# Attention over pairs of batches on 128 partitions, in nine chunks a pair

### What does this kernel compute?

```python
q_s = softmax(q, axis=-1)                 # per row, over the 64 columns
k_s = softmax(k, axis=2)                  # per column, over the 576 rows of a batch and head
kv  = einsum('bhsd,bhse->bhde', k_s, v)
x   = einsum('bhsd,bhde->bhse', q_s, kv)  # -> 4608 rows of 512
# stage B: rows with x @ w_skip > 0 choose an expert by argmax(x @ w_gate), others pass
#   x += gate * (relu(x @ w1[e]) @ w2[e])          8 experts, 512 -> 1024 -> 512
# stage C: every row chooses an expert by argmax(norm(x) @ norm(emb).T / tau)
#   out = gate * (relu(x @ w1[e]) @ w2[e])
```

### Which lines change?

The attention takes two batches (a pair) at a time, on all 128 partitions. Each batch gives four chunks of 128 rows, and its last 64 rows share a ninth, mixed chunk, in which either batch has 64 partitions. The maxima of k over a partition's rows are taken by folding with elementwise maxima in place of a strided reduction. The diagonal matrix and the matmul with ones are replaced by a transposition whose input is a column of maxima read with stride zero. The exponential of q is taken after its transposition, as the copy out of PSUM; the differences of k go into another tile than the one they come from. The router's logits are computed for each chunk, with the chunk's rows stationary and the router's 17 columns moving, so that they need no copy and no transposition back. The heads' columns in the value tile carry a column of ones each. All loops over batches are unrolled. The load of the first expert's weights is issued after the second pair's loads, and GpSimd's split of half of them follows the other attention work of GpSimd, but for the last scatter. The token order within a partition follows the new layout.

```diff
--- before.py
+++ after.py
-J = 6
-PT = S // J
+G = 9
+SUP = B // 2
...
+        MAIN = (slice(0, 4), slice(5, 9))
+        SIDE = (slice(0, 64), slice(64, P))
+        EK_MAIN = (slice(0, 4), slice(6, 10))
+        EK_MIXED = (4, 5)
+        KV_CHUNKS = (((0, 0), (1, 1), (2, 2), (3, 3), (4, 4)), ((5, 4), (6, 5), (7, 6), (8, 7), (9, 8)))
...
+            def load_k(b):
+                x = b % 2
+                sp.dma_start(kb[:, :, MAIN[x], :].rearrange("p h j d -> p h (j d)"), main_rows(k, b)
+                             ).then_inc(s[f"k_in{x}"], 16)
+                sp.dma_start(kb[SIDE[x], :, 4, :], mixed_rows(k, b)).then_inc(s[f"k_in{x}"], 16)
+            def load_q(n):
+                for x in range(2):
+                    sp.dma_start(qb[:, :, MAIN[x], :].rearrange("p h j d -> p h (j d)"), main_rows(q, 2 * n + x)
+                                 ).then_inc(s["q_in"], 16)
+                    sp.dma_start(qb[SIDE[x], :, 4, :], mixed_rows(q, 2 * n + x)).then_inc(s["q_in"], 16)
+            def load_v(n):
+                for x in range(2):
+                    sp.dma_start(vaug[SIDE[x], 4, :, 0:DH], mixed_rows(v, 2 * n + x)).then_inc(s["v_in"], 16)
+                for x in range(2):
+                    for h in range(H):
+                        sp.dma_start(vaug[:, MAIN[x], h, 0:DH],
+                                     v[2 * n + x, h, 0:4 * P, :].rearrange("(p j) d -> p j d", j=4)).then_inc(s["v_in"], 16)
+            load_k(0)
+            load_q(0)
+            load_k(1)
+            load_v(0)
+            for n in range(1, SUP):
+                sp.wait_ge(s["ksub"], 2 * n - 1)
+                load_k(2 * n)
+                sp.wait_ge(s["ksub"], 2 * n)
+                load_k(2 * n + 1)
+                sp.wait_ge(s["qsub"], G * n)
+                load_q(n)
+                sp.wait_ge(s["kv"], 2 * n)
+                load_v(n)
+                if n == 1:
+                    for c in range(NCH):
+                        w_load(sp, 0, c, w_first)
...
+            def subtract_qmax(n, j):
+                if j == 0:
+                    pool.wait_ge(s["qmax"], n + 1)
+                if n > 0:
+                    pool.wait_ge(s["tq"], G * (n - 1) + j + 1)
+                pool.tensor_tensor(qs[:, j, :, :], qb[:, :, j, :], qmax[:, :, j:j + 1].to_broadcast([P, H, DH]),
+                                   ALU.subtract).then_inc(s["qsub"], 1)
...
+            for n in range(SUP):
+                if n > 0:
+                    scatter(n - 1)
+                if n < SUP - 1:
+                    for j in range(G):
+                        subtract_qmax(n + 1, j)
...
+            pool.wait_ge(s["ksub"], B)
+            pool.wait_ge(s["qsub"], G * SUP)
+            for i in range(KC * F // SPAN):
+                split0(i)
...
+                main = ek[:, EK_MAIN[x], :, :].rearrange("p j h d -> p (j h d)")
+                nc.scalar.activation(main, main, ACT.Exp)
+                side = ek[SIDE[x], EK_MIXED[x], :, :].rearrange("p h d -> p (h d)")
+                nc.scalar.activation(side, side, ACT.Exp).then_inc(s["ek"], 1)
...
+            def q_part(n, j):
+                g = G * n + j
+                act.wait_ge(s["tq"], g + 1)
+                if g >= 2:
+                    act.wait_ge(s["mm"], g - 1)
+                raw = ps[:, 4, :].rearrange("p (r t) -> p r t", t=P)
+                if j == 4:
+                    nc.scalar.activation(eqTm[:, 0, :, 0:64], raw[:, :, 0:64], ACT.Exp)
+                    nc.scalar.activation(eqTm[:, 1, :, 64:P], raw[:, :, 64:P], ACT.Exp).then_inc(s["eqT"], 1)
+                else:
+                    nc.scalar.activation(eqT[:, (j % 5) % 2, :, :], raw, ACT.Exp).then_inc(s["eqT"], 1)
...
+                                            kpart[:, b % 2, 2 * r:2 * r + 2, :].rearrange("p a d -> p (a d)"),
+                                            ident[:, :])
                 i.then_inc(s["kT"], 1)
             def k_max_rows(b):
-                pe.wait_ge(s["kdiag"], b + 1)
-                nc.tensor.matmul(ps[0:PT, 7, :], ones[:, 0:PT], kdiag[:, :, :].rearrange("p r c -> p (r c)"),
-                                 start=True, stop=True).then_inc(s["kbc"], 1)
-            def kv(b, bank):
...
+                for r in pairs:
+                    for n, (slot, g) in enumerate(KV_CHUNKS[b % 2]):
+                        i = nc.tensor.matmul(kv_ps[:, r, 0:2 * (DH + 1)],
+                                             ek[:, slot, 2 * r:2 * r + 2, :].rearrange("p h d -> p (h d)"),
+                                             vaug[:, g, 2 * r:2 * r + 2, :].rearrange("p h d -> p (h d)"),
+                                             start=(n == 0), stop=(n == 4))
+                if pairs[-1] == PAIRS - 1:
                     i.then_inc(s["kv"], 1)
...
+            def q_T(n, j):
+                g = G * n + j
+                pe.wait_ge(s["qsub"], g + 1)
+                if g > 0:
+                    pe.wait_ge(s["eqT"], g)
+                for r in range(PAIRS):
+                    i = nc.tensor.transpose(ps[:, 4, r * P:(r + 1) * P], qs[:, j, 2 * r:2 * r + 2, :].rearrange("p h d -> p (h d)"),
+                                            ident[:, :])
...
+            def mm(n, j):
+                g = G * n + j
+                if g == 0:
+                    pe.wait_ge(s["ksub"], 2)
+                if g == 1:
+                    pe.wait_ge(s["router"], 1)
+                pe.wait_ge(s["kvn"], 2 * n + (1 if j < 4 else 2))
+                pe.wait_ge(s["eqT"], g + 1)
+                if g >= 2:
+                    pe.wait_ge(s["xev"], g - 1)
+                if j == 4:
+                    parts = ((eqTm[:, 0, :, :], 0), (eqTm[:, 1, :, :], 1))
+                else:
+                    parts = ((eqT[:, (j % 5) % 2, :, :], j // 5),)
+                for r in range(PAIRS):
+                    for i, (rows_of, x) in enumerate(parts):
+                        ins = nc.tensor.matmul(ps[:, 2 * (g % 2) + r // 2, 130 * (r % 2):130 * (r % 2) + 130],
+                                               rows_of[:, r, :], kvn[:, x, r, :], start=(i == 0), stop=(i == len(parts) - 1))
+                ins.then_inc(s["mm"], 1)
...
+            q_T(0, 0)
+            k_max_T(1)
+            k_max_rows(1)
+            kv(0, (0, 1, 2))
+            kv(0, (3,))
+            for n in range(SUP):
+                last = n == SUP - 1
+                for j in range(G):
+                    if j < G - 1:
+                        q_T(n, j + 1)
+                    elif not last:
+                        q_T(n + 1, 0)
+                    mm(n, j)
+                    if j == 0:
+                        kv(2 * n + 1, (0, 1, 2))
+                        kv(2 * n + 1, (3,))
+                    else:
+                        x_T(n, j - 1)
+                    if j == 1:
+                        if n > 0:
+                            ranks(n - 1)
+                        if not last:
+                            k_max_T(2 * n + 2)
+                    if j == 2 and not last:
+                        k_max_rows(2 * n + 2)
...
+            def k_fold(b):
+                x = b % 2
+                dve.wait_ge(s[f"k_in{x}"], 32 * (b // 2 + 1))
+                rows_of = kb[:, :, MAIN[x], :]
+                st.then(dve.tensor_tensor(t1[:, :, :, :], rows_of[:, :, 0:2, :], rows_of[:, :, 2:4, :], ALU.max))
             def k_partial(b):
-                dve.wait_ge(s["k_in"], 16 * (b + 1))
-                dve.wait_ge(s["kT"], b)
-                dve.tensor_reduce(kpart[:, :, :], kb[:, :, :, :].rearrange("p h j d -> p h d j"), AX,
+                x = b % 2
+                if b >= 2:
+                    dve.wait_ge(s["kT"], b - 1)
+                st.then(dve.tensor_tensor(kpart[:, x, :, :], t1[:, :, 0, :], t1[:, :, 1, :], ALU.max))
+                dve.tensor_tensor(kpart[SIDE[x], x, :, :], kpart[SIDE[x], x, :, :], kb[SIDE[x], :, 4, :],
                                   ALU.max).then_inc(s["kpart"], 1)
...
             def k_subtract(b):
+                x = b % 2
                 dve.wait_ge(s["kbc"], b + 1)
-                dve.wait_ge(s["kpart"], b + 1)
-                rows_of = ps[0:PT, 7, :].rearrange("p (h d) -> p h d", d=DH)
-                dve.tensor_tensor(kb[:, :, :, :], kb[:, :, :, :],
-                                  rows_of.unsqueeze(2).to_broadcast([PT, H, J, DH]),
+                if b >= 2:
+                    dve.wait_ge(s["kv"], b - 1)
+                rows_of = ps[:, k_bank(b), :].rearrange("p (h d) -> p h d", d=DH)
+                dve.tensor_tensor(ek[:, EK_MAIN[x], :, :].rearrange("p j h d -> p h j d"), kb[:, :, MAIN[x], :],
+                                  rows_of.unsqueeze(2).to_broadcast([P, H, 4, DH]), ALU.subtract)
+                dve.tensor_tensor(ek[SIDE[x], EK_MIXED[x], :, :], kb[SIDE[x], :, 4, :], rows_of[SIDE[x], :, :],
                                   ALU.subtract).then_inc(s["ksub"], 1)
-            def q_max(b):
```

(168 more changed lines are left out.)

496 lines of the change are left out of this document (201 added, 295 removed).

### What did one profiled run look like?

How to read it: one execution, slowest core, us unless ns; L and a number is a source line. 1 busy time by engine, 2 the same in 40 slices (tenths; PEclk the granted TensorE clock), 3 DMA queues, 4 the chain that set the end, 5 groups by cost and what they waited for, 6 DMA issues and landing times.

```text
span 1253.2 us, 26460 instructions
## 1 busy us (share of the span) xinstructions
PE 1107.5 (88%) x5958; PEld 926.0 (74%) x5959; DVE 667.2 (53%) x1908; ACT 460.3 (37%) x797; POOL 222.6 (18%) x305
## 2 busy tenths in 40 slices
PE   2678877768399799999999994999999999999997
PEld 1657666657178688888888873888888888888886
DVE  5686767876555685758575554522333343224432
ACT  2343344435153554444353331422424242224421
POOL 3213343333500110101011000100010101000110
PEclk9897868889699899999999996999999999999999
DMA  9665654441373352524234102521243434123440
GB/s 262 116 112 137 152 138 102 105 107 45 111 281 115 120 207 85 193 74 160 88 115 141 50 25 77 192 76 67 95 173 108 158 120 149 50 84 117 172 168 30
DMA packets 97449, 152.94 MB, mean 122 GB/s; under 512 B 44743, under 2 KB 57031, under 8 KB 97424
## 3 DMA queue, kind: packets, MB, share of 16 engines
q1 hardware_dynamic: 73632, 72.01, 22.0%
q0 software_dynamic: 22576, 80.62, 18.4%
q10 hardware_dynamic: 1216, 0.04, 0.1%
HBM read 122.86 MB, written 30.83 MB: 123 GB/s over the span
## 4 chain that ended last, share of the span: by engine, by line
PE 78%; DVE 13%; issue 6%; DMA 2%; DVEq 0%; POOL 0%; SPq 0%; ACT 0%; POOLq 0%; ACTq 0%
PE ps L1147 29%; PE ps L1165 29%; PE ps L482 5%; PE ps L1177 4%; DVE kpart L632 3%; PE ps L1140 2%; DVE w_high_place L651 2%; PE ps L1194 2%; PE ps L514 2%; DVE xb L690 1%; PE ps L1186 1%; PE ps L524 1%; DMA xa<-rows 1%; PE ps L535 1%; DMA w_high_place<-in_k 1%
## 5 line engine op out<-in xcount | busy, mean ns | idle before, releaser
L1165 PE MATMUL ps<-wts,hs 128*128 x1608 | 402.5, 399 | 1.7 <-DVE outb L1280 1.6
L1147 PE MATMUL ps<-wts,xs 128*128 x1608 | 383.4, 395 | 12.3 <-DVE wts L1253 7.2
L1147 PEld LDWEIGHTS ps<-wts,xs 128*128 128x128 f32 x1608 | 306.6, 191 | 78.2 <-issue 13.9
L1165 PEld LDWEIGHTS ps<-wts,hs 128*128 128x128 f32 x1608 | 292.2, 188 | 60.2 <-issue 2.6
L1258 DVE TENSOR_TENSOR xs<-ps,xs 128x512 fp32r<-128x512 f32 x69 | 47.7, 691 | 232.3 <-ACT xs L1065 232.3
L1103 ACT ACTIVATE hr<-ps 128x512 f32<-128x512 f32 x134 | 80.1, 598 | 232.2 <-PE ps L1147 228.3
L1072 ACT CAST hs<-ps 128x512 fp32r<-128x512 f32 x134 | 78.2, 585 | 212.8 <-PE ps L1165 146.0
L1264 DVE TENSOR_TENSOR hs<-ps,hs 128x512 fp32r<-128x512 f32 x134 | 91.8, 686 | 115.2 <-ACT hs L1072 107.4
L250 POOL DMA_DIRECT2D stage<-in_w x52 | 39.3, 756 | 388.3 <-DVE wts L1253 371.9
L1253 DVE TENSOR_TENSOR wts<-stage,wts 128x2048 f32 x48 | 107.5, 2283 | 0.0
L1058 ACT CAST wts<-stage 128x2048 f32 x48 | 89.1, 1908 | 0.5 <-issue 0.2
(11 more groups left out here) (190 smaller groups left out, 1120.4 us busy)
## 6 DMA issues: line engine op xcount, KB each, us to landing
stage<-in_w POOLq DMA_DIRECT2D x52, 1024.0 KB, 7.6
xa<-rows SPq DMA_DIRECT2D x69, 256.0 KB, 2.7
xring<-rows SPq DMA_DIRECT2D x67, 258.0 KB, 2.9
w_high_place<-in_k SPq DMA_DIRECT2D x8, 1152.0 KB, 7.6
w_low_place<-in_q SPq DMA_DIRECT2D x8, 1152.0 KB
vaug<-in_v SPq DMA_DIRECT2D x64, 144.0 KB, 4.2
stage<-in_w SPq DMA_DIRECT2D x4, 1024.0 KB, 9.2
rows<-padrow SPq DMA_DIRECT2D x14, 258.0 KB, 4.3
```

Source lines behind the costliest of these rows:

```text
L1147: i = nc.tensor.matmul(ps[:, 1 + half, :], xs[:, a, c, :], wts[:, bass.ds(x & 1, 1), w, c * F + half * 512:c * F + half * 512 + 512].rearr ...
L1165: i = nc.tensor.matmul(ps[:, 5, :], hs[:, a, c, :], wts[:, bass.ds(x & 1, 1), w, KC * F + c * D:KC * F + (c + 1) * D].rearrange("p o n -> ...
```

### How long did it take before?

| | |
|---|---|
| time, median of 3 runs | 1253.76 us (1252.38 to 1254.53) |
| the profiled execution: its time / its span | 1254.76 us / 1253.2 us |
| PE busy in the span | 1107.5 us (88%), 5958 instructions |
| DVE busy | 667.2 us (53%) |
| ACT busy | 460.3 us (37%) |
| POOL busy | 222.6 us (18%) |
| mean granted TensorE clock, share of full | 0.938 |
| last index of the attention's rows computed (start of L752, eighth time) | 324.4 us |

### What did the forecast say?

TensorE was taken as the limit, with VectorE nearly full too: 22 us saved a pair x 3.3 pairs = 73 us, against some 8 us at the start and 3 us at the scatter, net about 62 us less: 1190 us, between 1163 and 1228.

### Did it help?

Run time went down by 4.5%.

The changed kernel takes 1195.64 us, median of 4 runs (1193.7 to 1197.08), against 1253.07 us beside it: ratio 0.9545, 95% interval 0.952 to 0.957, 57.4 us less. The profiled execution took 1197.08 us, its span is 1195.3 us.

A forecast was written before the change was run, and what follows sets the result against it.

The forecast's parts named there:

- The length of a pair: Attention: two batches from kv to kv should take 52 to 56 us against 76.
- TensorE as the limit: Attention: TensorE sets the pair's pace, with 15% less work, about 27 us of a batch's 32, and few waits left.
- VectorE's work: Attention: VectorE's 31 us a batch become 23 to 24, by the fold, smaller maxima and outputs, and fewer small calls.
- The keys' preparation ahead of need: Attention: the key preparation runs ahead of the batch that needs it; no size of its own given.
- The fold at 2.7 us: Key maxima on VectorE: the strided reduction of 5.39 us a batch becomes three elementwise maxima of some 2.7 us.
- The start: First batch's kv, at 27.38 us before, must wait for the values of two batches, some 8 us later.
- The scatter: End of the attention: the last scatter sends nine chunks, not six, some 3 us more.
- The strongest way to the other side: Attention chunks: a chain through shared single buffers sets 8.5 us each, pair stays 76 us, 1262 us total; slower 0.07.

### Why was the prediction right, and the steps that missed?

The prediction said 1190 us, 1163 to 1228, faster; measured were 1195.6 us, 57.4 us less than before.

**The main cause.** The kernel is faster mainly because VectorE has less to do for two batches, 37.7 us against 56.2, and TensorE waits for it and then runs at a lower clock; fewer matmuls are the smaller part. The fold of the key maxima is one third of it: put alone into the kernel before it brought 18.5 us, and taken out of the changed kernel it cost 20.1 us. Most of the rest is fewer instructions by the full 128 partitions. With 7.3 us of VectorE work a pair repeated, the changed kernel lost 26.9 us; with the number of matmuls and transpositions of two batches restored, 11.5 us; with both, 35.6 us. On 96 partitions the parts that need no pairs (unrolling, fold, stride-zero transposition, logits with the rows stationary) brought 19.5 us together, so the pairs add 37.9 us net: about 52 us in the batches, less 13.8 us that they lose at the start and at the last scatter. The 35.6 us that came back with both are two thirds of the 52.

What makes up the last third isn't shown. The run with both put back 7.3 of some 17.7 us of VectorE work, and no run put back the ScalarE work that the change saves, 9 us a pair, 5.5 us of it by taking q's exponential as the copy out of PSUM (2.75 us a batch before). In two pairs of the changed kernel TensorE waits 15.4 us for these exponentials and 11.1 us for VectorE, so ScalarE may have a share.

**The length of a pair: right, but by two errors that cancel.** 52 to 56 us for two batches were forecast in place of 76. From kv to kv it is 54.9 us on average (164.8 us for three), and the batches in all bring 53.7 + 16.9 = 70.6 us, where 73 were forecast. But the forecast filled the pair with 54 us of TensorE's work and few waits. In the two middle pairs TensorE was busy for 42.5 us and idle for 13.4 us. That the sum came out was luck.

**TensorE as the limit: wrong, and this is the step that failed.** The forecast took TensorE for the engine that sets the pair, with 15% less work, 27 us of a batch's 32, and few waits left. TensorE was busy for 30 us a batch before and 20 to 22 us after, with 339 instructions a pair in place of 381. Its busy time fell by 29%, but the work in it by 20% (an estimate, busy time times granted clock: 47.3 us in two batches before, 38 us after); the rest is the clock, 0.79 before and 0.94 and 0.85 after. TensorE is idle in the new pair for 13 of 55 us, almost as long as before (16 of 76). Giving it back 57 instructions a pair made it busy for 3.6 us more, because the granted clock rose from 0.94 and 0.85 to 0.97 and 0.94, and cost 11.5 us in the kernel. Extra VectorE work did the reverse: the pair became 9.0 us longer for 7.3 us of it, and 5.5 of the 9.0 us are TensorE's own 340 instructions, which took 48.0 us in place of 42.5, the clock falling to 0.82. The forecast had no term for the clock.

The Trainium skill, in "TensorE: Matmul & The Clock Gate", section "What's actually happening", says that the array runs at 2.4 GHz or at half of that by how busy it was just before. The traces agree: with the logits' matmuls moved behind the key maxima, eight matmuls after a hole of 4.74 us took 1.94 us at a granted clock of 0.50, and in the order of the kernel before 1.06 us at 1.00.

What a microsecond of VectorE work is worth on this path depends on where it stands. At the key maxima the fold spared VectorE some 13 us in the kernel before and brought 18.5 us, and some 10 us in the changed kernel and was worth 20.1 us. Repeated outputs of chunks, maxima of q and norms, 29 us in all, cost 26.9 us.

**VectorE's work: forecast too high at both ends.** 31 us a batch were to become 23 to 24. It was 28.1 us a batch before (56.2 us in two; the 31 us are those of a stretch of 40 us, longer than a batch) and 18.9 us after.

**The keys' preparation ahead of need: wrong.** It does run ahead of the batch that needs it, and the forecast left few waits for it; it is still on the path. Without the fold the changed kernel loses 20.1 us for 2.7 us of VectorE work a pair, about as much as the kernel before gains by the fold, and TensorE's waits for the key maxima in two pairs grow from 6.2 to 12.9 us. The key maxima's instructions stand in VectorE's fixed order between the chunks' outputs, and TensorE's next transposition waits for them in its own.

**The fold at 2.7 us: too low.** It takes 3.3 us, because its second and third step last 1.43 us each while GpSimd subtracts q's maxima, and 0.69 us while it doesn't:

```profile
129.03 1.21 DVE L641 TENSOR_TENSOR t<-kb 128x1024 f32<-128x1024 f32 x1
129.20 4.90 POOL L327 TENSOR_TENSOR qs<-qb,qmax 128x512 f32<-128x512 f32 x3 [1.20 <-DVE qmax L679]
130.28 1.43 DVE L647 TENSOR_TENSOR kpart<-t 128x512 f32<-128x512 f32 x1
131.74 1.43 DVE L648 TENSOR_TENSOR kpart<-kpart,kb 64x512 f32<-64x512 f32 x1
...
160.90 0.69 DVE L647 TENSOR_TENSOR kpart<-t 128x512 f32<-128x512 f32 x1
161.63 0.68 DVE L648 TENSOR_TENSOR kpart<-kpart,kb 64x512 f32<-64x512 f32 x1
```

This is the timeline of the changed kernel (start us, us, engine, what); DVE is VectorE, POOL is GpSimd. The Trainium skill, in "SBUF — State Buffer", section "SBUF: two separate sides", says that a VectorE operation with two SBUF inputs and a GpSimd operation that reads SBUF hold a shared port pair in turn, each for a whole instruction. The trace agrees in that one 0.69 us step becomes 1.43 us beside a GpSimd instruction of 1.06 us.

**The start: right in size (9.4 us, 8 forecast), by luck.** The forecast had the first kv wait for the values of two batches. In the timeline of the changed kernel it waits for something else:

```profile
17.04 12.66 SPq L287 DMA_DIRECT2D vaug<-in_v  x16
...
36.01 0.69 DVE L670 TENSOR_TENSOR ek<-kb,ps 64x512 f32<-64x512 f32 x1
...
36.75 7.62 PE L492 MATMUL ps<-vaug,ek 128*128 128x130 f32 x40 [3.08 <-DVE ek L670]
```

The last load of values was issued by 29.7 us. The kernel lets the first kv (L492) start only after the keys of both batches have been subtracted, and it starts at 36.75 us, when VectorE ends the second batch's subtraction (L670, 36.01 + 0.69 = 36.70 us). VectorE began that batch's fold only at 26.5 us, after q's maxima and the norms of the expert embeddings.

**The scatter: right, a little short.** From the last indices to stage B it takes 22.8 us and not 18.4, 4.4 us more for nine scatters in place of six (3 forecast).

**The logits with the rows stationary, the stride-zero transposition and the unrolling: about nothing together.** With the fold they bring 19.5 us on 96 partitions (12 to 23 by its interval), the fold alone 18.5. With the logits' matmuls placed behind the key maxima the same four parts brought 0.0 us; in the old place ahead of them, 19.5 us. The stride-zero transposition and the unrolling were not run by themselves.

**The strongest way to the other side** was a chain per chunk of 8.5 us that would keep a pair at 76 us. The chain is there: the transposition of q waits for ScalarE's exponential, 20.9 us in the stretch from 90 to 240 us with the mixed chunk's share. But a chunk of it takes 3.8 us, here from one square sum of ScalarE to the next (start us, us, what, in the changed kernel's chain of waits), and with all that stands between chunks 6.2 us, a ninth of the pair:

```profile
136.18 0.72 ACT sq L427 x2
136.90 0.50 ACT eqT L418
137.53 0.63 PE ps L506 x4
...
140.01 0.72 ACT sq L427 x2
```

### What carries over to other kernels?

Before sizing a change on an engine that looks full, ask how much of its busy time is its own work and how much is a low clock that another engine's wait has caused: here TensorE's busy time fell by 29% with 11% fewer instructions and, by estimate, 20% less work. Where two engines take turns, work removed from the one that the other waits for can be worth more than its own length, by the clock: 1.4 and 2 times at the key maxima here, but 0.9 times for work at other places, so the place has to be looked at. Check a sum that comes out against its terms: here a pair's length was right with 12 us too much work and 13 us of waits left out. And a block of matmuls that fills a wait is worth its place: moving it behind the wait cost about as much as the fold of the key maxima had won.

### What did the runs show of the hardware?

A strided maximum over four rows (2048 elements a partition) took 3.68 us on VectorE, 1.8 ns an element, and over six rows (3072 elements) 5.39 us; the elementwise maximum of 1024 results took 1.21 us and one of 512 results 0.69 us, or 1.43 us beside GpSimd's subtraction. Against that, the subtraction by GpSimd gained nothing from the fuller partitions: 8 instructions of 5.34 us became 36 of 1.27 us on average, 42.7 and 44.5 us in all. Half of the 36 took 1.06 us or less, the longest 2.43 us. While VectorE's elementwise maxima over two SBUF tiles ran beside them, three of them took 4.90 us.
